# Windowed attention with two expert stages: the value products issued for one pair of heads in every step instead of two pairs in every second step

## The edit

`weigh` now handles one pair of heads and is called in every step, four steps behind the scores (two behind that pair's transposes). Pair 0 of a block, before multiplied in step 1 of the next four together with pair 1, is now multiplied in step 0, ahead of `turn_rows`; pair 2 moves from step 3 to step 2, ahead of `gate`. Pairs 1 and 3 and the sinks' products keep their steps. `pv_done` counts once per pair instead of once per two pairs, and the copies that wait for it use the new count.

```diff
         def weigh(j, b):
             i, k0, g = of(j)
             pair_out(j, b)
-            pair_out(j + 1, b)
...
             if k0 == 0 and has(b, 4 * g - 1):
                 pe.wait_ge(oT_ready, b * NBLK + g)
             first = 1 if i == 0 else 0
-            for k in (k0, k0 + 1):
-                for c in range(first, 2):
-                    for hh in range(2):
-                        h = 2 * k + hh
-                        mm = pe.matmul(o_ps[hh * DH:(hh + 1) * DH, k * P:(k + 1) * P],
-                                       values[:, key_block(i, c), h * DH:(h + 1) * DH], probsT[:, k, hh, c, :],
-                                       start=(k == 0 and c == first), stop=False, skip_group_check=True)
+            k = k0
+            for c in range(first, 2):
+                for hh in range(2):
+                    h = 2 * k + hh
+                    mm = pe.matmul(o_ps[hh * DH:(hh + 1) * DH, k * P:(k + 1) * P],
+                                   values[:, key_block(i, c), h * DH:(h + 1) * DH], probsT[:, k, hh, c, :],
+                                   start=(k == 0 and c == first), stop=False, skip_group_check=True)
             mm.then_inc(pv_done, 1)
-            if k0 == 2:
+            if k0 == PAIRS - 1:
...
-            if s % 2 == 1 and has(b, s - 4):
-                weigh(s - 5, b)
+            if has(b, s - 4):
+                weigh(s - 4, b)
             if s % 4 == 0 and has(b, s - 5):
                 turn_rows((s - 5) // 4, b)
...
                 if has(b, j - 4):
-                    act.wait_ge(pv_done, b * QSTEPS + (j // 2 - 1))
+                    act.wait_ge(pv_done, b * STEPS + (j - 3))
...
                 if has(b, j - 4):
-                    dve.wait_ge(pv_done, b * QSTEPS + (j // 2 - 1))
+                    dve.wait_ge(pv_done, b * STEPS + (j - 3))
```

## The computation

```python
def _attn_ref(q, k, v, n_sink, window):
    scores = scale * np.matmul(q, k.transpose(0, 1, 3, 2))
    keep = is_sink | in_window
    scores = np.where(keep, scores, -1000000000.0)
    scores = scores - np.max(scores, axis=-1, keepdims=True)
    a = np.exp(scores)
    a = a / (np.sum(a, axis=-1, keepdims=True) + 1e-09)
    return np.matmul(a, v).astype(np.float32)

def reference(**kwargs):
    attn_out = _attn_ref(**attn_kwargs)
    x = np.ascontiguousarray(attn_out.transpose(0, 2, 1, 3)).reshape(B * S, H * D)
    x = _moe_ref(x=x, **moe_kwargs)
    return _moe2_ref(x=x, **moe2_kwargs)
```

## Baseline

| | before |
|---|---|
| median of three executions | 1041.56 us (1040.56 to 1042.9) |
| profiled execution, its own time | 1037.5 us |
| span of the profiled execution | 1035.9 us |
| TensorE busy, whole span | 960.2 us (93%) |
| VectorE / ScalarE busy, whole span | 485.5 us (47%) / 483.8 us (47%) |
| 140 to 180 us (attention): TensorE / VectorE / ScalarE busy | 38.69 / 31.52 / 33.57 of 40 us |
| granted TensorE clock, 140 to 180 us | 1.00 |

### One profiled run, no edit

How to read it: one execution, slowest core, us unless ns; L and a number is a source line. 1 busy time by engine, 2 the same in 40 slices (tenths; PEclk the granted TensorE clock), 3 DMA queues, 4 the chain that set the end, 5 groups by cost and what they waited for, 6 DMA issues and landing times. The chain is left out here.

```text
span 1035.9 us, 23988 instructions
## 1 busy us (share of the span) xinstructions
PE 960.2 (93%) x5870; PEld 775.9 (75%) x5871; DVE 485.5 (47%) x1714; ACT 483.8 (47%) x1164; POOL 233.7 (23%) x355
## 2 busy tenths in 40 slices
PE   5999999993899999999999999569999999999995
PEld 3777777772688788888888888458888888888884
DVE  4778778777356334562536632725111151111132
ACT  5878888883345234363535533415222252222251
POOL 2234334431112111111221311311111111121221
PEclk7999999997999999999999999889999999999998
DMA  5233332352663311542335510148111142111110
GB/s 179 77 123 117 124 116 100 123 195 94 228 223 123 110 42 46 180 160 77 113 126 197 192 35 32 46 141 317 42 42 50 41 163 79 41 41 41 41 42 1
DMA packets 45124, 110.36 MB, mean 107 GB/s; under 512 B 5932, under 2 KB 6812, under 8 KB 45088
## 3 DMA queue, kind: packets, MB, share of 16 engines
q1 hardware_dynamic: 36064, 86.91, 24.6%
q0 software_dynamic: 8880, 22.43, 5.9%
q10 hardware_dynamic: 144, 0.60, 0.2%
HBM read 86.32 MB, written 25.46 MB: 108 GB/s over the span
## 5 line engine op out<-in xcount | busy, mean ns | idle before, releaser
L990 PE MATMUL h_ps<-slots,xhi 128*128 (+1 forms) x440 | 180.8, 411 | 5.2 <-DVE xlo L1142 4.8
L990 PE MATMUL y_ps<-slots,hThi 128*128 x440 | 180.9, 411 | 3.9 <-DVE hTlo L1198 3.9
L992 PE MATMUL y_ps<-slots,hTlo 128*128 x440 | 174.0, 395 | 0.0
L991 PE MATMUL y_ps<-slots,hThi 128*128 x440 | 173.8, 395 | 0.0
L991 PE MATMUL h_ps<-slots,xhi 128*128 (+1 forms) x440 | 173.6, 395 | 0.0
L992 PE MATMUL h_ps<-slots,xlo 128*128 (+1 forms) x440 | 173.4, 394 | 0.0
L1198 DVE TENSOR_TENSOR hTlo<-hT_ps,hThi 128x512 fp32r<-128x512 f32 x110 | 70.9, 686 | 181.1 <-ACT hThi L1121 181.0
L1090 ACT ACTIVATE hid<-h_ps 128x512 f32<-128x512 f32 x110 | 65.9, 599 | 191.7 <-PE h_ps L992 191.7
L1142 DVE TENSOR_TENSOR xlo<-x_ps,xhi 128x512 fp32r<-128x512 f32 x57 | 39.4, 691 | 240.2 <-ACT xhi L1096 240.0
L1116 ACT ACTIVATE yrow<-y_ps,paybuf 128x512 f32<-128x512 f32 x55 | 37.9, 688 | 216.7 <-PE y_ps L992 216.7
L848 DVE TENSOR_TENSOR slots<-staging,slots 128x1024 f32 (+1 forms) x96 | 113.8, 1243 | 6.3 <-ACT slots L842 3.9
(11 more groups left out here) (186 smaller groups left out, 1495.4 us busy)
## 6 DMA issues: line engine op xcount, KB each, us to landing
staging<-in_w SPq DMA_DIRECT2D x48, 1024.0 KB, 5.7
xin<-bucket SPq DMA_DIRECT2D x57, 256.0 KB, 2.7
raw<-in_qk SPq DMA_DIRECT2D x24, 520.0 KB, 3.5
values<-in_v SPq DMA_DIRECT2D x24, 256.0 KB, 3.7
bucket<-zeros POOLq DMA_DIRECT2D x10, 264.0 KB, 2.3
bucket<-zeros SPq DMA_DIRECT2D x6, 264.0 KB, 2.9
paybuf<-bucket POOLq DMA_DIRECT2D x55, 8.0 KB, 2.1
consts<-in_consts ACTq DMA_DIRECT2D x1, 584.0 KB, 5.7
```

The source lines that it names most:

```text
L990: pe.matmul(out, lhs_hi[:, c, :], hi, start=(start and k == 0), stop=False, skip_group_check=True)
L991: pe.matmul(out, lhs_hi[:, c, :], lo, start=False, stop=False, skip_group_check=True)
L992: mm = pe.matmul(out, lhs_lo[:, c, :], hi, start=False, stop=(stop and k == len(chunks) - 1), skip_group_check=True)
```

## A guess before measuring

The prediction took a loop through all three engines, as tight as nearly full TensorE, to bound attention. From 1041.6 us, 11.8 us of added products less some 2 us gave 1041.6 + 9.8 = 1051.4 us, range 1045 to 1054.5 us.

## Measured

New time over old: 1.0108, so slower.

| | before | after |
|---|---|---|
| median of four executions | 1041.06 us (1038.88 to 1042.9) | 1052.53 us (1051.01 to 1052.69) |
| ratio to before, 95% interval | | 1.0108 (1.0089 to 1.0127) |
| profiled execution, its own time / span | 1037.5 / 1035.9 us | 1051.0 / 1049.5 us |
| TensorE / VectorE / ScalarE busy | 960.2 / 485.5 / 483.8 us | 973.3 / 485.2 / 481.7 us |
| last copy to `oT` starts at | 241.03 us | 253.01 us |

The kernel is slower by 11.5 us; the profiled executions, of which the one before lay 3.6 us under its median, differ by 13.6 us in their spans. Both traces start their first copy to `oT` at 30.36 us, so 253.01 - 241.03 = 12.0 us of the 13.6 us arise inside the attention stage.

What follows compares the result with a forecast made beforehand.

Steps and rivals of the forecast that it cites:

- The loop without slack: In attention, a loop through TensorE, VectorE and ScalarE, from one copy to `oT` to the next, has almost no slack: 9.30 us a block.
- The size of the main term: Pair 0's eight products between the copy to `oT` and its transposes lengthen each block by 0.55 us, 11.8 us in sum.
- the 2 us that were taken off: Deduction from the sum: 0.1 us a block of slack VectorE's order may hide, and first blocks running in another rhythm.
- Pair 2 ahead of the gate costs nothing: Pair 2's products, put ahead of the gate, fill time in which TensorE waits, and add nothing.
- The way to the other side: Attention loop has slack, TensorE alone bounds the block: about 5 us of waits returned, 1036.5 us; faster by over 0.2%: 0.10.

## Afterwards

### Why the prediction was right

**The main cause.** A block ends with ScalarE's copy of its sum to `oT`, and the next block's first products and the transposes of `oT` both wait for that copy. Pair 0's eight products now stand between the copy and everything that hangs on it, in a loop through TensorE, VectorE and ScalarE that had no slack; each block takes 9.89 us instead of 9.29. With pair 0 alone moved the kernel took 1055.04 us (ratio 1.0137, 1.0108 to 1.0166) and its block 9.90 us, as with the whole change (1052.53 us, ratio 1.0108). Where the time goes, by the distances from the start of one copy to `oT`, us:

| kernel | to the gate's products | from there to the next copy | block |
|---|---|---|---|
| before | 5.10 | 4.19 | 9.29 |
| the change | 5.71 | 4.18 | 9.89 |
| pair 0 alone moved | 5.71 | 4.19 | 9.90 |
| pair 2 alone moved | 5.39 | 4.22 | 9.61 |
| the change, transposes of `oT` first | 5.54 | 4.22 | 9.76 |
| pair 0 alone, normalising later | 5.57 | 4.18 | 9.75 |
| before, normalising later | 4.94 | 4.18 | 9.12 |

**More work for TensorE is not the cause.** Eight products that stand alone hold TensorE for 0.58 us and sixteen together for 1.02, so the change adds about 0.3 us of work a block, which the prediction didn't count. With pair 0 alone moved, which adds half of that, TensorE was busy for only 36.51 of 40 us from 140 to 180 (38.69 before) and stood idle for 0.67 us ahead of the gate, and the block was as long as with the whole change.

**The loop without slack: right.** The prediction read a round from the transposes of `oT` through the normalising, the maxima of pair 1, the sinks' copy and split, the gate and the scores and maxima of pair 3 back to the copy to `oT`. Two edits of VectorE's order alone bear out the leg through the normalising: with the normalising put behind the maxima of pair 1, the kernel before fell to 0.9960 (0.9941 to 0.9978) of its time, and the kernel with pair 0 alone moved from 1.0137 to 1.0071 of the time before, with its block 0.15 us shorter. The leg behind the gate shows in the table: however late the gate, the next copy follows it after 4.18 to 4.22 us. One thing about the gate the prediction left out: its products don't read the sinks' tile. As the kernel's text reads, they wait for it because it keeps the sinks' transposes and the gate's results in one PSUM tile, `attn_misc`, and writes the one only when VectorE has read the other. Two tiles instead of one were not tried.

From 140 to 180 us TensorE was busy for 38.69 of 40 us before the change, VectorE for 31.52. The Trainium skill, Perfetto Trace Analysis, Identifying the Most-Contended Engine, says to take the engine with the highest occupancy as the bottleneck and to improve that one first, and adds that matmul busy time is a poor measure of TensorE's headroom. No run here puts a number on that headroom, but the rule alone would have missed what was to be had: in that stretch VectorE was the least busy of the three (ScalarE 33.57 us), and moving one of its operations gave about 4 us.

**The size of the main term: nearly right.** Eight products were put at 1.09 / 2 = 0.55 us; on the way they take 0.58 us from start to start, and the block grew by 0.60. The sum for 23 blocks was 11.8 us and the attention stage grew by 12.0. The agreement is partly luck: with 0.60 us for 20 full blocks and 0.30 for three half ones the sum would be 12.9, and 0.9 us of it was not lost, because the blocks around a batch's start grew by only 0.27 to 0.53 us. So of the 2 us that were taken off for slack and for the first blocks, about half was there. The measured median rose by 11.5 us, the forecast said 9.8.

**Pair 2 ahead of the gate costs nothing: true in the change, wrong as a reason.** The prediction let its products fill time in which TensorE waits. That wait was 0.23 us and the products take 0.58, so with pair 2 alone moved the block grows to 9.61 us and the kernel to 1044.71 us (ratio 1.0038, 1.0019 to 1.0058). Moved together with pair 0 it adds nothing, because two legs lead to the gate and the later one counts. The rows of the whole change show both: the sinks' tile is ready at 162.69 us, 0.15 before the gate, and pair 2's products, begun at 162.10, hold TensorE until 162.68. The legs are: through VectorE's sinks' tile, late by 0.61 us because of pair 0, and through TensorE's own queue, late by 0.29 us because of pair 2 (5.71 and 5.39 against 5.10). The costs stand side by side and don't add.

**It isn't only the order inside step 0.** With the transposes of `oT` put ahead of pair 0's products the kernel still took 1049.54 us, ratio 1.0092 (1.0065 to 1.0118), with a block of 9.76 us. The transposes are early again, but the products that give VectorE the ranks (the places of the rows in their experts' lists, which it takes ahead of pair 1's maxima) are as late as before that edit, and the gate is only 0.17 us earlier. This leg through the ranks is not in the prediction. This run keeps pair 2 ahead of the gate; pair 0 behind the transposes with pair 2 in its old place was not tried. The trace says what to expect of it: the sinks' tile was ready only 0.16 us before the gate, as in the kernel before, so by that leg alone the gate would start no earlier.

**The finer counts cost nothing that shows.** With the products counted pair by pair in their old steps the kernel took 1039.81 us, ratio 0.9991 (0.9977 to 1.0004).

**The way to the other side** was a loop with slack and TensorE as the only bound, where filling the waits ahead of the gate would have brought 5 us. The waits did shrink, from 7.6 to 2.3 us, and nothing was won: the gate's products start later, not earlier.

### What to carry to other kernels

In a software pipeline with fixed order, look for the round that comes back to the same instruction one block later, and add up its legs before spreading work more evenly: work that moves forward past a wait for the round's own result lengthens it, by its full duration where the round has no slack, even if the engine has as much to do as before. A short wait on a nearly full engine is a measure of slack only up to its length; products of 0.58 us in a gap of 0.23 us lengthened the round by about the rest (0.31 us). Where two legs meet, measure each move alone: here the two together cost no more than the larger, and a move that looks free may be hidden only by its neighbour. And ask of a wait whether the work needs the result, or only the buffer that it sits in.

### What the runs showed of the hardware that was not expected

Two groups of eight products, with a semaphore wait and an increment between them, ran as one group of sixteen in 1.09 us, the same as without them. A group that stands behind other work shows mostly 0.17 us of issue in front of its weight load, and eight products that stand alone hold TensorE for 0.58 us, more than half of the 1.02 us of sixteen.

The clock at the start of the attention stage differs from trace to trace. From 30 to 43 us the granted clock was 1.00 in the traces before and after the change, and 0.71 to 0.87 in those of the six experiments; such a figure is a mean over time at the upper level of 2.4 GHz and time at the lower of 1.2 GHz. In the run whose products were only split it was 0.83, with 0.50 from 20 to 30 us, where TensorE was busy for 8.32 of 10 us, and its second copy to `oT` came 10.69 us after the first, against 9.16 us in the kernel before. So the first blocks of these traces are not to be compared; from 60 us to 240 us the traces set side by side in the table show a clock of 1.00, but for one block of the run with pair 2 alone moved. No run shows what brought the clock down.

The wait ahead of the gate came back in 20 of 23 blocks. The Trainium skill, Perfetto Trace Analysis, Optimization Strategy, notes that a gap which repeats for a stretch of the kernel can mean that SBUF or PSUM ran short. The kernel agrees as far as its text goes: the gate waits for VectorE only because both use the one PSUM tile `attn_misc`, and in the changed kernel pair 0's products wait 0.34 us for the copy out of the one tile `attn_out`. A second tile of either kind was not tried. The order of the work moves the gap too: with the normalising later and no buffer added, the 7.6 us in 20 cases fell to 1.1 us in 3.
